# Attention values and the next group's scores issued back to back between MoE blocks

**Trace summary.** The page is one execution under the profiler, slowest core; times in us unless marked ns, Lnnn a source line. Parts: engine busy times, 40 slices in busy tenths (PEclk is TensorE's granted clock), DMA queues, the critical chain, the costliest instruction groups (busy, mean ns, idle before and its releaser), DMA issues.

```text
span 1769.9 us, 23443 instructions
## 1 busy us (share of the span) xinstructions
PE 1749.9 (99%) x9816; PEld 1433.6 (81%) x9816; DVE 705.8 (40%) x1116; ACT 462.1 (26%) x747; POOL 81.2 (5%) x34
## 2 busy tenths in 40 slices
PE   7999999999999999999999999999999999999999
PEld 6788888888888888888888888888888888888887
DVE  6666555656555555655721212121212212121211
ACT  4433332323232323333431212121212112121211
POOL 3310000000000000001330000000000000000000
PEclk9999999999999999999999999999999999999999
DMA  8002020202010100103320101010010101010000
GB/s 345 25 7 90 1 95 0 89 6 89 6 71 24 65 29 6 53 0 119 102 89 1 48 1 47 0 47 0 0 47 0 47 0 47 0 47 0 24 0 24
DMA packets 18750, 74.88 MB, mean 42 GB/s; under 512 B 2080, under 2 KB 2080, under 8 KB 15392
## 3 DMA queue, kind: packets, MB, share of 16 engines
q1 hardware_dynamic: 18144, 73.41, 11.6%
q10 hardware_dynamic: 576, 1.05, 0.2%
HBM read 55.57 MB, written 18.87 MB: 42 GB/s over the span
## 4 chain that ended last, share of the span: by engine, by line
PE 96%; DVE 3%; ACT 1%; DMA 0%; issue 0%; ACTq 0%
PE banks L580 92%; PE banks L562 1%; PE banks L543 1%; DVE act L471 1%; PE banks L550 1%; DVE act L473 0%; ACT act_hi L302 0%; ACT act L296 0%; DVE act_lo L475 0%; ACT weights L264 0%; DVE act L463 0%; DMA qk_in<-in_qk 0%; DVE rowsum_eps L436 0%; PE banks L602 0%; DVE probs L441 0%
## 5 line engine op out<-in xcount | busy, mean ns | idle before, releaser
L580 PE MATMUL banks<-x_hi,weights 128*128 128x512 f32 x2864 | 887.1, 391 | 1.2 <-DVE act L473 1.2
L580 PEld LDWEIGHTS banks<-x_hi,weights 128*128 128x128 f32 x2864 | 535.2, 188 | 113.3 <-DVE act L473 1.4
L580 PE MATMUL banks<-x_lo,weights 128*128 128x512 f32 x1432 | 557.8, 390 | 0.0
L580 PE MATMUL banks<-act_hi,weights 128*128 128x512 f32 x1152 | 362.0, 395 | 0.5 <-DVE act_lo L475 0.5
L580 PEld LDWEIGHTS banks<-x_lo,weights 128*128 128x128 f32 x1432 | 269.1, 188 | 56.3
L580 PE MATMUL banks<-weights,act_hi 128*128 128x512 f32 x864 | 266.0, 389 | 0.0
L580 PEld LDWEIGHTS banks<-act_hi,weights 128*128 128x128 f32 x1152 | 211.6, 188 | 44.7 <-DVE act_lo L475 0.9
L497 DVE TENSOR_TENSOR act<-act,banks 128x512 f32<-128x512 f32 x108 | 74.3, 688 | 417.4 <-PE banks L580 413.5
L580 PE MATMUL banks<-act_lo,weights 128*128 128x512 f32 x576 | 224.9, 391 | 0.0
L580 PEld LDWEIGHTS banks<-weights,act_hi 128*128 128x128 f32 x864 | 162.2, 188 | 33.8
L356 ACT ACTIVATE act_hi<-act 128x512 fp32r<-128x512 f32 x108 | 68.4, 633 | 457.2 <-PE banks L580 395.9
(11 more groups left out here) (44 smaller groups left out, 579.3 us busy)
## 6 DMA issues: line engine op xcount, KB each, us to landing
qk_in<-in_qk SPq DMA_DIRECT2D x36, 512.0 KB, 5.8
y_scratch<-stage SPq DMA_DIRECT2D x9, 1024.0 KB, 5.0
stage<-y_scratch SPq DMA_DIRECT2D x9, 1024.0 KB, 6.5
raw<-in_w SPq DMA_DIRECT2D x12, 768.0 KB, 4.3
raw<-in_w SPq DMA_DIRECT2D x16, 512.0 KB, 12.4
v_rows<-in_v SPq DMA_DIRECT2D x32, 256.0 KB, 5.8
out<-v_rows SPq DMA_DIRECT2D x8, 1024.0 KB, 4.7
v_rows<-in_v ACTq DMA_DIRECT2D x4, 256.0 KB, 6.7
```

The lines of the kernel that those rows point to most:

```text
L580: last = nc.tensor.matmul(dst, stationary, moving, start=start and j == 0, stop=stop and j == 2)
```

**Starting point.**

| | before |
|---|---|
| time, median of 3 | 1772.51 us (1772.29 to 1773.1) |
| profiled execution | 1772.53 us, span 1769.9 us |
| TensorE matmul busy | 1749.9 us (99%) |
| VectorE busy | 705.8 us (40%) |
| ScalarE busy | 462.1 us (26%) |
| mean granted TensorE clock | 0.999 |
| chain that ended last | TensorE 96%, VectorE 3%, ScalarE 1% |

**Task.**

```python
# q, k, v: (8, 8, 576, 64); chunks of 64 tokens
scores = scale * np.matmul(q_c, k_c.transpose(0, 1, 2, 4, 3))
scores = scores - np.max(scores, axis=-1, keepdims=True)
attn = np.exp(scores)
attn = attn / (np.sum(attn, axis=-1, keepdims=True) + 1e-09)
out = np.matmul(attn, v_c)                      # reshaped to x: (4608, 512)
h = x @ w_in                                    # 512 x 2048
g = np.where(h > 0.0, h, np.exp(np.minimum(h, 0.0)) - 1.0)
y = g @ w_out
z = (1.0 / (1.0 + np.exp(-(y @ w_gate))) * (y @ w_val)) @ w_out2   # 1536 wide
```

**Patch.** The slots of the values move one block back, from 7 to 8, 14, 20 and 26, so that the values of group g stand in the slot of the scores of group g+1 (8, 14, 20), directly ahead of them. The last group's values still stand alone. The copy of the values to `stage` now also waits until VectorE has subtracted the maximum from the next group's scores, which lie in the left half of the same banks. The wait for the earlier copy moves from the scores to the values. In the first tile the shift is two blocks instead of three: scores and transposition come one block sooner, the values stay where they were.

```diff
--- before.py
+++ after.py
@@ -46,10 +46,10 @@
 
     def at(offset):
         return {SPACING * g + offset: g for g in range(GROUPS)}
-    S_AT, P_AT, O_AT = at(2), at(5), at(7)
+    S_AT, P_AT, O_AT = at(2), at(5), at(8)
     NORM_AT = at(3)
 
-    LATER = 3
+    LATER = 2
 
     ctx = ExitStack()
     with ctx:
@@ -274,6 +274,9 @@
 
             def stage_x(tile, g, src):
                 act.wait_ge(attn_done, GROUPS * tile + g + 1)
+                if g + 1 < GROUPS:
+
+                    act.wait_ge(shifted, GROUPS * tile + g + 2)
                 nc.scalar.activation(by_chunk(stage, g), src.rearrange("p c (a s) -> p c a s", a=PAIRS),
                                      ACT.Copy).then_inc(x_staged, 1)
 
@@ -553,6 +556,7 @@
 
             def attend(tile, g, dst):
                 pe.wait_ge(id_ready, 1)
+                wait(pe, x_staged, GROUPS * (tile - 1) + g)
                 pe.wait_ge(pT_ready, GROUPS * tile + g + 1)
                 pe.wait_ge(v_loaded[g], 16 * (tile + 1))
                 for a in range(PAIRS):
@@ -569,7 +573,8 @@
                     attend(tile, O_AT[t], right(ATTN_DUO))
                 if t in S_AT:
                     pe.wait_ge(id_ready, 1)
-                    wait(pe, x_staged, GROUPS * (tile - 1) + S_AT[t])
+                    if S_AT[t] == 0:
+                        wait(pe, x_staged, GROUPS * (tile - 1))
                     score(S_AT[t], left(ATTN_DUO))
                 if t in P_AT:
                     turn_probs(tile, P_AT[t], left(ATTN_DUO))
```

**Effect.** The kernel now needs 0.73% less time.

| | before | after |
|---|---|---|
| time, median | 1772.4 us (1771.37 to 1773.1) | 1759.41 us (1759.13 to 1759.62) |
| ratio | | 0.9927, 95% interval 0.9916 to 0.9939 |
| span of the profiled execution | 1769.9 us | 1757.0 us |

The page of the changed kernel, against the earlier trace rows: the same matmuls, 10.7 us less of busy time on TensorE.

The account below looks back on a forecast made before the run. TensorE, busy 99% of the span, was taken to bound the kernel; merging 24 bursts would save between 6.7 and 9 us, likeliest near 8, from 1772.4 us, giving 1764.4 us, range 1762.6 to 1769.0.

Parts of the forecast that it names:

- The main cause, as forecast: In eight tiles, 24 bursts of 64x64 matmuls merge into others, each saving some 0.38 us of going in and coming out.
- The deduction that was not due: Between values and scores in merged bursts, waits and address work take about 0.1 us per pair, leaving 24 x 0.28 = 6.7 us.
- The full term: On TensorE, all going in and coming out of the 24 merged bursts is saved: 24 x 0.38 = 9 us.
- The step that failed: In the first tile, scores come one block earlier, where their inputs have long landed; no gain was counted.
- The side that was feared: Merged bursts outrun instruction supply or the later exponential delays the ELU chain: 0.1 us lost per pair, 1775 us; slower 0.03.

**Why the prediction was right in its direction and too small in its size.**

The forecast was 1764.4 us, 8 us less than before; measured were 1759.41 us, 13.0 us less than 1772.4.

**The main cause, as forecast: 24 fewer changes between large and quarter-size matmuls, 9.3 us of the 13.0.** The prediction said that a burst of 32 matmuls of 64x64 among the large ones costs 0.83 us, only 0.45 of it for the matmuls themselves, and that a merged burst pays the other 0.38 us once. That is what happened: the distance from one group's transposition to the next in a steady tile fell from 18.52 to 18.13 us, 0.39 per pair. With everything changed but TensorE issuing the values 12 large matmuls earlier, the kernel took 1768.69 us; with them adjacent 1759.41. The difference, 9.28 us, is 24 x 0.387. With the values and scores adjacent but one full-size matmul between them the kernel took 1768.68 us, as much as with 12 large ones. So the gain is in the change of matmul size, not in moving the copy or the waits, nor in interrupting the large matmuls less often. Nor is it the number format: the matmul put between was f32 like the small ones, where the large ones are fp32r. The Trainium skill, page "TensorEngine Tiling (Array Packing)", section "Tiling Modes", says that changing the tiling mode drains TensorE, while going from tile to tile does not. By that rule the merged burst saves one way out and one way in, and the runs agree; the page gives no price, the runs here give 0.39 us for what one pair of bursts saves, of which at least 0.27 us, by an estimate, are the two changes themselves.

**The deduction that was not due.** The prediction took the full saving, 9 us, and leaned back to 8 for waits and address work between the two halves. The trace after shows none: the scores' first weight load starts 0.46 us behind the values' first, 32 x 14 ns. The full term was right, and a little small (9.3). Taken whole it would have given about 1763 us, still inside the range; what put the result outside is the next step.

**The step that failed: the first tile was taken to have nothing to give.** The prediction said that the scores coming one block earlier there only needed their inputs to have landed. It asked what the move could harm and not what it could help, although in the kernel before TensorE's longest wait for the probabilities, ahead of a transposition in the first tile, was 3.0 us. This term, put at nothing, measured 3.7 us: 2.2 us of wait and 1.4 us of clock in the traces. With all but the adjacency changed, the kernel was 3.7 us faster than 1772.4 us (4.0 against the 1772.71 taken beside it); with the adjacency but the first tile's scores at their old place, it took 1763.14 us, 3.7 us more than with them moved. The adjacency is worth 9.26 us without the earlier scores and 9.28 us with them, so the two parts add up: 9.3 + 3.7 = 13.0 us.

**Why one block earlier is worth that.** It is a collision that the move happens to avoid, by 0.05 us: luck, since the prediction did not count on it. Before, VectorE's addition of the epsilon, eight elements per partition, took 2.04 us instead of 0.17, since GpSimd was subtracting a weight block (47.48 to 49.83 us) and the addition ended with it at 49.86. The transposition waited 2.98 us. In the changed kernel the addition starts at 45.11, GpSimd's operation having ended at 45.06, takes 0.17 us, and the wait is 0.75 us. That this is GpSimd and not the place of the scores was shown in the kernel before alone: with one weight rounding moved a block later, so that GpSimd was idle at that time, the reduction ahead of the addition started no earlier, the addition took 0.17 us, the wait 1.09 us and the kernel 1769.61 us, about 3 us less. The Trainium skill, page "SBUF — State Buffer", section "Who interferes with whom", says that a `tensor_scalar` in a two-port mode and a GpSimd operation exclude each other for the whole instruction. The durations 2.04 and 0.17 us fit it, though the profile does not name the mode; the reduction ahead of it, which by the same section never contends, took 0.68 us though GpSimd began in the middle of it.

**The wait cost more than its length.** Behind the 2.98 us wait the granted clock fell to half for a stretch: the transposition and six large matmuls took 3.31 us instead of 1.87. With three extra reductions, 2.13 us, put into the changed kernel ahead of the same transposition, the wait grew to 2.95 us, the clock stood at 0.78 and 0.80 in the two 4 us stretches behind 48 us, and the kernel took 1762.92 us, 3.5 us more. In the run with a wait of 1.09 us the clock stayed at 1.00. The cost is not fixed: nine of 27 further executions of the kernel before were about 1 us shorter, at a mean granted clock of 1.000 instead of 0.999. The Trainium skill, page "TensorE: Matmul & The Clock Gate", section "What's actually happening", says that an idle TensorE falls back to the lower level. The three traces with a wait of 3 us agree.

**The side that was feared.** The prediction's way to a slower kernel was that 64 small matmuls in a row would outrun the supply of instructions, or that the later exponential would hold up the ELU. Neither shows: in the merged burst the second 32 start at the pace of the first (weight loads 0.56 us long in both), and TensorE waits for nothing that it did not wait for before.

**What to carry to other kernels.**

Where small-tile matmuls are sprinkled between full-size ones, price the change of size from the trace (start to start of the large matmuls around a burst, less the large one and the small ones' own spacing) and gather the bursts: here one change fewer each way was worth 0.39 us, and a single full-size matmul between them gave it all back. When a change shifts a phase of work by a block, go through the list of long waits and ask of each whether the shift removes it, not only whether it adds one; a wait of 3 us on a busy TensorE can also cost about half as much again in clock (1.4 to 1.6 us in three traces). A tiny VectorE operation that takes 2 us and ends together with a GpSimd one is a sign of a collision, and a small reordering removed it here.

**What the runs showed of the hardware that was not expected.**

An addition of 8 elements per partition on VectorE took 2.04 us beside GpSimd's tensor operation, and 0.17 us without it. The ELU's small step on VectorE (128x512, SBUF to SBUF) shows the like in the kernel before: 0.43 us at 52.12 with GpSimd idle, 1.15 us at 43.85, where GpSimd ran from 42.32 to 44.73. Behind a wait of 2.95 to 2.99 us the traces of three kernels show the half clock (1.4 us lost before the change, 1.6 us in each of the other two), behind one of 1.09 us the full clock. Where the slow stretch begins is not fixed by the wait: before the change it covered the transposition itself (1.12 us instead of 0.66), in the run with the first tile's scores at their old place it came after it (0.66 us), with a granted clock of 1.00 in the stretch of the wait and 0.57 in the next.
